# Three unused float32 products on TensorE ahead of an MLP's first product

## What was changed

Between unit 1's `pooled_values` and the MLP's loop, TensorE is given three products. Each has the 128x128 identity as its weights and 512 columns of unit 0's attention weights (`a_loc`, float32) as its moving operand, and writes bank 5 of PSUM, which the MLP's second step overwrites later. They carry no wait and release nothing, and nothing reads what they write.

```diff
             values(1)
             pooled_values(1)
 
+            for i in range(3):
+                e.matmul(banks[:, 5, :], ident, work0["a_loc"][:, 0:512], start=True, stop=True)
+
 
             for n in range(MLP_STEPS):
```

## What the kernel has to compute

```python
out_local = softmax(scale * q @ k.T where |i - j| < 4) @ v
out_d = softmax(scale * q_d @ k_d.T) @ v_d        # q_d, k_d, v_d: means of 4 positions
x = (repeat(out_d, 4) + out_local)                # 1152 tokens x 512
r = np.maximum(x @ w_in, 0.0)                     # 512 x 2048
x = (s * (r * r) + b) @ w_out                     # 2048 x 512
for e in range(4):
    out += p[:, e:e+1] * (np.maximum(x @ w1[e], 0.0) @ w2[e])   # 512 x 1024, 1024 x 512
```

## Baseline

| | before |
|---|---|
| time, median of 3 (lowest, highest) | 664.55 us (664.54, 666.46) |
| time of the profiled execution | 664.37 us |
| its span | 662.1 us |
| its mean granted TensorE clock | 0.997 |
| TensorE busy | 646.2 us, 98% |
| VectorE, ScalarE, GpSimd busy | 197.1, 190.2, 141.5 us |
| DMA, mean over the span | 60 GB/s |

### Profiler output for the unedited kernel

The page is one execution under the profiler, slowest core; times in us unless marked ns, Lnnn a source line. Parts: engine busy times, 40 slices in busy tenths (PEclk is TensorE's granted clock), DMA queues, the critical chain, the costliest instruction groups (busy, mean ns, idle before and its releaser), DMA issues.

```text
span 662.1 us, 10464 instructions
## 1 busy us (share of the span) xinstructions
PE 646.2 (98%) x4556; PEld 599.9 (91%) x4556; DVE 197.1 (30%) x369; ACT 190.2 (29%) x392; POOL 141.5 (21%) x127
## 2 busy tenths in 40 slices
PE   4799999999999999999999999999999999999998
PEld 3699999999999999999999999999999999999996
DVE  6465653534332223121212121212121212121212
ACT  3766454343332353122211122211122211111110
POOL 4575560010000362233310133310122320000000
PEclk9899999999999999999999999999999999999999
DMA  9694410000003333000033000033000000000001
GB/s 292 250 308 146 92 37 24 26 30 1 2 0 128 128 128 127 1 1 0 1 128 127 1 1 0 1 128 124 4 1 0 1 1 0 1 25 23 24 26 48
DMA packets 8576, 39.47 MB, mean 60 GB/s; under 512 B 1084, under 2 KB 1212, under 8 KB 5444
## 3 DMA queue, kind: packets, MB, share of 16 engines
q1 hardware_dynamic: 8388, 38.70, 17.1%
q10 hardware_dynamic: 144, 0.12, 0.1%
HBM read 36.45 MB, written 2.36 MB: 59 GB/s over the span
## 4 chain that ended last, share of the span: by engine, by line
PE 95%; DVE 2%; ACT 1%; DMA 1%; issue 0%; SPq 0%; DVEq 0%; ACTq 0%
PE banks L557 46%; PE banks L600 30%; PE banks L577 14%; PE banks L475 1%; PE banks L488 1%; PE banks L526 1%; PE banks L538 1%; PE banks L497 1%; PE banks L504 1%; DMA q_in<-q_dram 1%; DVE x L910 0%; DVE x L924 0%; PE banks L513 0%; ACT g_hi L816 0%; DVE banks L934 0%
## 5 line engine op out<-in xcount | busy, mean ns | idle before, releaser
L557 PE MATMUL banks<-x,w_hi 128*128 128x384 f32 x1152 | 299.3, 341 | 3.9 <-DVE x L910 3.5
L557 PEld LDWEIGHTS banks<-x,w_hi 128*128 128x128 f32 x1152 | 210.8, 189 | 13.5 <-issue 4.5
L557 PE MATMUL banks<-x,w_lo 128*128 128x384 f32 x576 | 196.1, 340 | 0.0
L1068 POOL TENSOR_TENSOR w_lo<-w_raw,w_hi 128x512 fp32r<-128x512 f32 x86 | 110.5, 1290 | 348.9 <-ACT w_hi L698 348.6
L1016 DVE SCALAR_TENSOR_TENSOR g_lo<-banks,g_hi 128x384 fp32r<-128x384 f32 x96 | 53.6, 558 | 322.4 <-ACT g_hi L834 322.4
L834 ACT ACTIVATE g_hi<-banks 128x384 fp32r<-128x384 f32 x96 | 47.3, 492 | 324.9 <-PE banks L557 322.5
L600 PE MATMUL banks<-w_lo,g_hi 128*128 128x512 f32 x288 | 114.0, 396 | 0.0
L600 PE MATMUL banks<-w_hi,g_hi 128*128 128x512 f32 x288 | 113.7, 395 | 0.0
L600 PE MATMUL banks<-w_hi,g_lo 128*128 128x512 f32 x288 | 111.9, 388 | 0.0
L557 PEld LDWEIGHTS banks<-x,w_lo 128*128 128x128 f32 x576 | 108.7, 189 | 0.0
L600 PEld LDWEIGHTS banks<-w_hi,g_lo 128*128 128x128 f32 x288 | 54.1, 188 | 12.9
(11 more groups left out here) (76 smaller groups left out, 313.2 us busy)
## 6 DMA issues: line engine op xcount, KB each, us to landing
w_raw<-w_dram SPq DMA_DIRECT2D x16, 1024.0 KB
w_raw<-w_in_dram SPq DMA_DIRECT2D x3, 1024.0 KB
w_raw<-w_out_dram SPq DMA_DIRECT2D x3, 1024.0 KB
v_buf<-vwin_dram SPq DMA_DIRECT2D x12, 216.0 KB
q_in<-q_dram SPq DMA_DIRECT2D x6, 384.0 KB, 5.8
out_dram<-acc SPq DMA_DIRECT2D x9, 256.0 KB, 2.0
v_tok<-vtok_dram SPq DMA_DIRECT2D x1, 1280.0 KB, 8.6
k_all<-k_dram SPq DMA_DIRECT2D x3, 396.0 KB, 4.9
```

The lines of the kernel that those rows point to most:

```text
L557: mm = e.matmul(h, a[:, fb, P * k:P * (k + 1)], m, start=(k == 0 and j == 0), stop=(k == KB - 1 and j == 2))
L1068: e.tensor_tensor(w_lo[i][:, fb, :], w_raw[i][:, fb, :], w_hi[i][:, fb, :].bitcast(F32), ALU.subtract).then_inc(w_lo_pool, 1)
```

## Expected

TensorE, busy for 98% of the span, was taken to bound the kernel. Added products hide in the hole and the first twelve drop from 3.90 to about 2.15 us: 664.55 - 1.75 = 662.8 us, between 662.1 and 664.6 us.

## Measured

Change in run time: -0.34%.

| | before | after |
|---|---|---|
| time, median (lowest, highest) | 664.43 us (663.35, 666.69), 14 runs | 662.48 us (661.81, 663.62), 14 runs |
| ratio, 95% interval | | 0.9966 [0.9956, 0.9975] |
| profiled execution: time, span | 664.37, 662.1 us | 663.62, 661.8 us |
| mean granted clock | 0.997 | 1.000 |

The kernel became faster by 0.34% (0.25 to 0.44%) by the ratio; the medians are 1.95 us apart, which is 0.29%. The profiled execution of the changed kernel is the slowest of its 14, 1.14 us over their median, so its span says little by itself; its stretches say more.

A forecast was written before the change was run, and what follows sets the result against it.

The forecast's parts named there:

- The main cause: Before the MLP's first product: TensorE's 3.54 us idle hole drops the granted clock to 0.50; filling it keeps 1.00.
- The price of the added products: In the hole before the MLP: three float32 products of 512 columns, at most about 0.95 us each, 2.9 us together.
- the way to a slower kernel: At the hole: products cost 5.73 us, overrun it by 2.19 us; 664.95 us, or 666.7 if clock falls; slower chance 0.03.
- a slack of 0.7 us: Idle time left between the added products' end near 28.1 us and the MLP's first product; no clock drop expected.
- an idle stretch of 2 us near 8 to 10 us: Early in the kernel before: about 2 us idle left the clock at 1.00, taken as ground for expecting no drop.
- The size of the loss: MLP's first twelve products: 3.90 us against 2.11 us for twelve later ones, 1.79 us lost; about 2.15 us expected afterwards.
- Nothing given back later: Behind the MLP's first twelve products: everything, bound by TensorE, moves up by 1.75 us.

## Review

### Why the prediction was right, and where it was short

The forecast was 662.8 us, between 662.1 and 664.6 us; measured were 662.48 us. It gave "within 0.3%" a chance of 0.74. The medians are 0.29% apart and the ratio says 0.34% (0.25 to 0.44%), so on which side of 0.3% the gain lies is not settled.

**The main cause, right.** The gain is the granted clock. Ahead of the MLP TensorE is idle for 3.5 to 4.2 us, and behind that hole the clock stood at 0.50 (1.2 GHz) in all three profiles of the kernel before; the first twelve products then took 3.90, 3.87 and 4.18 us. With the three products in the hole the clock stood at 1.00 and the twelve took 2.36 us. That it is the filling of the hole and not the mere presence of instructions was shown with three products of 8 columns at the same place: they left 2.74 us of the hole idle, the clock fell, the twelve took 4.18 us, and the kernel took 664.38 us, the time of before. The timed executions say the same: the mean granted clock was 0.994 to 0.997 in all 27 of the kernel before that have it on record, and 0.999 or 1.000 in all 14 of the changed kernel.

The Trainium skill ("TensorE: Matmul & The Clock Gate", Part 1: The HAM clock gate) says that how busy the array has been sets its clock, and names two levels for a kernel that keeps one or two cores of a die busy. The traces agree: with the hole filled the clock stayed up and with it empty the clock fell, and windows inside a level show 0.50 or 1.00 and nothing between.

**The price of the added products, right.** The prediction took at most 0.95 us each, from five products on strips of the array in 1.91 us, and 2.9 us for three. They took 2.84 us, ended inside the hole and moved nothing. With six of them, which overrun the hole, the kernel took 664.46 us, 1.98 us more than with three: outside the hole they are paid for. That also answers the way to a slower kernel that the prediction named, in which each product costs 1.91 us.

**That a slack of 0.7 us leaves the clock alone, right; its ground, weak.** The ground was an idle stretch of 2 us near 8 to 10 us that left the clock at 1.00. In the changed kernel 0.68 us stayed idle, and the clock did not fall. With one product in place of three, 2.65 us stayed idle, and the clock fell at about 28.6 us, 28.6 - (25.54 + 1.12) = 1.9 us behind the end of that product. So idle time of about 2 us can be followed by a fall or not, and the early stretch did not settle it. The 0.68 us is far less than that; where between the two the risk begins was not measured.

**The size of the loss, undersized.** This is the step that fell short. The prediction read 1.79 us off a single profile, as 3.90 us for the first twelve products less 2.11 us for twelve later ones, and expected the first twelve at 2.15 us afterwards. Two errors stand in that term, and they point in opposite directions.

The first made it too large. Behind an idle stretch the twelve took 2.36 us at the full clock, and 2.11 us only with work right before them (six added products). So of that profile the loss was less: from the MLP's first product to the 24 products behind unit 2's scores it took 5.73 us before and 4.24 us after, which is 1.49 us lost and 0.30 us less than was read.

The second made it too small, and it is the larger one: that profile shows the mild case. The clock was low for 3.4 us in two profiles of the kernel before (1.49 and 1.47 us lost) and for 6.8 us in the third (1.87 us lost); with three products of 8 columns it was low for 6.8 us too, and 2.56 us were lost. Of 27 timed executions of the kernel before, 11 have the mean clock of the short stretch, 0.997, and a median of 663.84 us; 16 have that of the long one, 0.994 or 0.995, and a median of 665.06 us. The changed kernel's 662.48 us lies 1.36 us below the first and 2.58 us below the second. Weighted by their numbers that is 2.1 us, an estimate, beside 1.95 us between the medians of the result. That the forecast of 1.75 us came as near as it did is partly luck: the two errors partly cancelled.

The same page of the Trainium skill says in Part 1 that the gate's observation is free-running, so that one kernel can change level at different points from run to run. The three profiles of before agree: the fall came at 28.8, 29.0 and 26.8 us, twice as the MLP's first product started and once deep in the hole. That a free-running observation is the reason was not tested.

**Nothing given back later, right.** From the start of the 24 products to the end it is 627.6 to 627.7 us in all eight profiles, filled hole or empty. The chain of waits there is almost all TensorE's products, so what is gained ahead of it arrives at the end in full.

### What to carry to other kernels

Where TensorE bounds a kernel and waits for some microseconds on another engine, look at the granted clock of the work behind the wait: the wait may cost a second time. Unused products that fit inside the hole cost nothing and can keep the clock up; here it stayed up with 0.7 us left idle and it fell, in 21 of 22 timed executions, with one product or three narrow ones in the hole, which left 2.65 us or more idle in the profiles. Price them from a row, since what overruns is paid for. Take the size of such a loss from several profiles, and from the mean granted clock of every timed execution, because the low stretch differs between executions, and compare stretches behind a common point, because the spans also carry whatever happened before it.

### What the runs showed that was not expected

- A fall inside the hole was followed by the longer low stretch: where the clock fell while TensorE was still idle (26.8, 27.8 and 28.6 us) it stayed at 0.50 for 6.8 us; where it fell at the start of work or behind it (28.8, 29.0 and 31.1 us), for 3.4 us. The part of the low stretch in which TensorE is idle costs nothing: the kernel before, third profile, was idle for 2.4 us of its 6.8 us and lost 1.87 us; with three products of 8 columns it was idle for 0.7 us and lost 2.56 us.
- The small products of the scores (22 columns, L475) slow down as well at the low clock, though less than the large ones: with three products of 8 columns their stretch took 1.43 us in the chain, against 0.91 us at the full clock, where the first twelve large ones took 4.18 us against 2.36 us at the full clock.
- Between the third and the fourth of six products TensorE stood for 0.50 us with nothing that the profile shows to wait for. A piece of the same kind, 0.35 to 0.99 us long, stands inside unit 0's `pooled_values` in six of the eight profiles. Their cause was not looked into.
- The MLP's first product started anywhere from 28.48 to 30.43 us in the profiles where nothing overran the hole. That spread is as large as the effect of the change.
